# The second batch's token-mixing sums without x; x added when the sums are emptied; queues reordered

**Trace summary.** How to read it: one execution, slowest core, us unless ns; L and a number is a source line. 1 busy time by engine, 2 the same in 40 slices (tenths; PEclk the granted TensorE clock), 3 DMA queues, 4 the chain that set the end, 5 groups by cost and what they waited for, 6 DMA issues and landing times.

```text
span 581.7 us, 8720 instructions
## 1 busy us (share of the span) xinstructions
PE 566.3 (97%) x3401; PEld 468.0 (80%) x3401; DVE 272.5 (47%) x560; ACT 218.2 (38%) x525; POOL 232.8 (40%) x255
## 2 busy tenths in 40 slices
PE   7989999999999999999989999999999999999997
PEld 4767778888888889999758888888888888888885
DVE  6999979966575464454637510233101133111112
ACT  5888865635252245043566532321101111111010
POOL 7899998534334242832558754501000002000000
PEclk9999999999999999999989999999999999999999
DMA  8999011221000016000021442201000001000002
GB/s 197 271 223 272 4 56 49 63 89 36 2 2 0 2 46 195 31 0 1 2 70 39 115 138 77 68 1 72 1 0 1 1 1 54 20 0 1 0 1 73
DMA packets 10057, 33.10 MB, mean 57 GB/s; under 512 B 1424, under 2 KB 2064, under 8 KB 10000
## 3 DMA queue, kind: packets, MB, share of 16 engines
q1 hardware_dynamic: 9216, 30.58, 18.9%
q0 software_dynamic: 480, 1.57, 0.7%
q10 hardware_dynamic: 320, 0.39, 0.2%
HBM read 29.39 MB, written 3.15 MB: 56 GB/s over the span
## 4 chain that ended last, share of the span: by engine, by line
PE 77%; DVE 11%; issue 4%; DMA 3%; ACT 2%; POOL 2%; ACTq 0%; DVEq 0%; POOLq 0%
PE banks L1191 75%; DVE e_sb L940 3%; DMA stage<-dft_s 2%; DVE pt_own L968 2%; DVE pt_prev L969 1%; PE banks L1380 1%; PE banks L1279 1%; DMA q_in<-qT 1%; DVE wch_lo L346 1%; DVE cs_lo L346 0%; DVE u L1184 0%; POOL fold_f L651 0%; POOL fold_f L655 0%; ACTq L703 0%; DVE both L1068 0%
## 5 line engine op out<-in xcount | busy, mean ns | idle before, releaser
L1170 DVE SCALAR_TENSOR_TENSOR h_lo<-banks,h_hi 128x512 fp32r<-128x512 f32 x48 | 33.2, 691 | 187.6 <-ACT h_hi L908 187.6
L908 ACT ACTIVATE h_hi<-banks 128x512 fp32r<-128x512 f32 x48 | 28.7, 597 | 200.7 <-PE banks L1191 200.7
L1191 PE MATMUL banks<-w_hi,h_hi 128*128 128x512 f32 x192 | 75.7, 394 | 0.0
L1191 PE MATMUL banks<-un_hi,w_hi 128*128 128x512 f32 x192 | 75.2, 392 | 0.0
L1191 PE MATMUL banks<-un_lo,w_hi 128*128 128x512 f32 x192 | 75.0, 390 | 0.0
L1191 PE MATMUL banks<-w_lo,h_hi 128*128 128x512 f32 x192 | 74.9, 390 | 0.0
L1191 PE MATMUL banks<-un_hi,w_lo 128*128 128x512 f32 x192 | 74.8, 390 | 0.0
L1191 PE MATMUL banks<-w_hi,h_lo 128*128 128x512 f32 x192 | 74.8, 389 | 0.0
L340 POOL TENSOR_TENSOR w_lo<-stage_mlp,w_hi 128x512 fp32r<-128x512 f32 x32 | 41.6, 1323 | 34.3 <-ACT w_hi L326 34.3
L1191 PE MATMUL banks<-tok_hi,z_hi 128*128 128x512 f32 x192 | 50.3, 343 | 0.5 <-issue 0.5
L1191 PE MATMUL banks<-tok_lo,z_hi 128*128 128x512 f32 x192 | 50.0, 342 | 0.0
(11 more groups left out here) (174 smaller groups left out, 1157.5 us busy)
## 6 DMA issues: line engine op xcount, KB each, us to landing
stage_mlp<-w SPq DMA_DIRECT2D x16, 512.0 KB, 3.5
v_sb<-v SPq DMA_DIRECT2D x8, 576.0 KB, 21.1
stage<-w_tok SPq DMA_DIRECT2D x6, 768.0 KB, 5.1
k_in<-kT SPq DMA_DIRECT2D x14, 198.0 KB, 14.6
q_in<-qT SPq DMA_DIRECT2D x14, 192.0 KB, 16.0
stage<-dft_s SPq DMA_DIRECT2D x3, 768.0 KB, 4.4
out<-u SPq DMA_DIRECT2D x5, 256.0 KB, 2.0
stage<-w_theta SPq DMA_DIRECT2D x2, 512.0 KB, 10.9
```

The costliest lines, as they stand in the source:

```text
L908: nc.scalar.activation(h_hi[:, g % 3], bank[UP_BANK[g % 3]][:], ACT.Relu).then_inc(hhi_done, 1)
L1170: nc.vector.scalar_tensor_tensor(out=h_lo[:, g % 3], in0=bank[UP_BANK[g % 3]][:], scalar=0.0, in1=h_hi[:, g % 3].bitcast(F32), op0=ALU.max ...
L1191: return pe.matmul(o, lhsT, rhs, start=start, stop=stop, skip_group_check=True)
```

**Timings so far.**

| what | value |
|---|---|
| median of 3 runs | 584.01 us |
| the profiled execution's own time | 583.45 us |
| span of its trace | 581.7 us |
| TensorE matmul busy | 566.3 us (97%) |
| VectorE busy | 272.5 us (47%) |
| ScalarE busy | 218.2 us (38%) |
| GpSimd busy | 232.8 us (40%) |
| mean granted TensorE clock | 0.996 |
| chain that ended last | PE 77%, DVE 11%, issue 4%, DMA 3%, ACT 2%, POOL 2% |
| GpSimd weight splits, L340, 128x512 | 32, mean 1323 ns |

**Reference program.**

```python
theta = x @ w_theta
zr, zi = x * np.cos(theta), x * np.sin(theta)
y = einsum('ts,bsd->btd', w_tok_r, zr) + einsum('ts,bsd->btd', w_tok_i, zi)
u = x + y                                  # the mixing sums, batch b of 2
x2 = u + np.maximum(u @ w_ch, 0.0)
mixed = np.real(fft(fft(x2, axis=1), axis=2))
u2 = x2 + mixed
un = (u2 - mean) / sqrt(var + 1e-6)
out = u2 + np.maximum(un @ w_ch1, 0.0) @ w_ch2
```

**Modification.** For the second batch `begin_sums` is gone: its first `mix` step starts the banks itself. A new tile `x_whole`, in the place of the second batch's x_lo, holds x_hi + x_lo, added by GpSimd in six parts during the last three mixing steps. When the sums are emptied, VectorE adds PSUM to it, ScalarE rounds the result from SBUF, and VectorE takes the rest after later channel tiles. The parts of u are emptied in another order. In the transform, the parts of the token spectrum are computed and read in another order, the second batch's zero row goes to bank 2 instead of 7, the first two `turn_un` come after `tokens(3)` together, and the statistics, the first MLP weight splits and the normalisation are reordered on ScalarE and VectorE.

```diff
@@ -112,6 +112,7 @@
 
         x_hi = [at(f"x_hi{b}", A + b * 2 * SZ_X, [P, ND, S], F32R) for b in range(B)]
         x_lo = [at(f"x_lo{b}", A + b * 2 * SZ_X + SZ_X, [P, ND, S], F32R) for b in range(B)]
+        x_whole = at("x_whole", A + 3 * SZ_X, [P, ND, S])
         A1 = A + 4 * SZ_X
         wth_hi = at("wth_hi", A1, [P, ND, D], F32R)
         wth_lo = at("wth_lo", A1 + SZ_W, [P, ND, D], F32R)
@@ -350,13 +352,11 @@
 
         def u_part(i):
 
-
-            if i < ND:
-                return bank[i][:], lambda x, b: x[b][:, i, 0:512]
-            d = 2 * (i - ND)
-            return bank[i][:].rearrange("p (d t) -> p d t", d=2), lambda x, b: x[b][:, d:d + 2, 512:S]
-
-
+            d = (0, 0, 1, 2, 2, 3)[i]
+            if i in (1, 4):
+                return (bank[4 + d // 2][:].rearrange("p (d t) -> p d t", d=2),
+                        lambda x, b: x[b][:, d:d + 2, 512:S])
+            return bank[d][:], lambda x, b: x[b][:, d, 0:512]
 
         LAG_TURN, LAG_PV = 3, 5
         LAG_ROUND_X = 4
@@ -387,15 +387,20 @@
         PARTS = 5
         EARLY, AHEAD = 2, 3
         UP_BANK = (6, 4, 5)
-        UN_AFTER = {2: (0,), 3: (1,), 4: (2, 3)}
+        ZERO_BANK = (7, 2)
+        UN_AFTER = {3: (0, 1), 4: (2, 3)}
         UN_NEXT = NF - TC
+
+        def part_of(i):
+
+            return ((0, 0), (0, 1), (1, 1), (1, 0), (2, 0))[i]
 
         def spec_part(b, i):
 
             o = bank[((0, 1, 6, 7, 0), (6, 2, 4, 7, 6))[b][i]]
             if i == PARTS - 1:
                 return o[0:1, 0:TOK], mid_hi[b][0:1], mid_lo[b][0:1]
-            d, cs = i // 2, i % 2
+            d, cs = part_of(i)
             return o[:, 0:(TOK, HALF_S)[cs]], spec_hi[b][cs][:, d], spec_lo[b][cs][:, d]
 
         def slot(t, mirror):
@@ -613,6 +618,12 @@
                                         ALU.subtract).then_inc(zlo_i, 1)
                 if t == 0:
                     whole_x(3)
+                if t >= B * NS - 3:
+                    pool.wait_ge(theta_mm, B * NS)
+                    for i in range(2 * (t - B * NS + 3), 2 * (t - B * NS + 4)):
+                        _, at_u = u_part(i)
+                        nc.gpsimd.tensor_tensor(at_u([x_whole], 0), at_u(x_hi, 1).bitcast(F32),
+                                                at_u(x_lo, 1).bitcast(F32), ALU.add).then_inc(whole_done, 1)
 
             for i in range(B * NH):
                 nc.gpsimd.iota(token_of[:, i:i + 1], pattern=[[0, 1]], base=i // NH * S + S - i % NH * P,
@@ -635,7 +646,7 @@
                 if i == 0:
                     pool.wait_ge(mixed_mm, B * NS)
                 if b and c == 0:
-                    pool.wait_ge(ulo_done, U_PARTS + m + 1)
+                    pool.wait_ge(ulo_done, U_PARTS + (1, 3, 4, 6)[m])
                 elif b:
                     pool.wait_ge(ulo_done, 2 * U_PARTS)
                 nc.gpsimd.tensor_tensor(y, x_hi[b][:, m, cols].bitcast(F32), x_lo[b][:, m, cols].bitcast(F32),
@@ -787,11 +798,14 @@
                         split_hi(act, first["dft_s"] + kt)
                 if s == 0 and b == 1 or t == B * NS - 1:
                     bb = b - 1 if t < B * NS - 1 else b
-                    act.wait_ge(mixed_mm, NS * (bb + 1))
+                    if bb == 0:
+                        act.wait_ge(mixed_mm, NS)
                     for i in range(U_PARTS):
                         src, at_u = u_part(i)
+                        if bb:
+                            act.wait_ge(sum_done, i + 1)
+                            src = at_u([x_whole], 0)
                         nc.scalar.copy(at_u(x_hi, bb), src).then_inc(uhi_done, 1)
-
 
             def copy_tokens(q):
                 b, m = q // NH, q % NH
@@ -834,7 +848,7 @@
                     act.wait_ge(zero_mm, b + 1)
                     if b:
                         act.wait_ge(u2_done, 2)
-                    row = bank[7][0:1]
+                    row = bank[ZERO_BANK[b]][0:1]
                     nc.scalar.copy(mixed_zero[0:1, 0:HALF_D].rearrange("p (i e) -> p i e", e=2), by_freq(row[:, 0:HALF_D]))
                     nc.scalar.copy(mixed_zero[0:1, HALF_D:HALF_D + 1], row[:, HALF_D:HALF_D + 1])
                     nc.scalar.copy(mixed_zero[0:1, D - 1:HALF_D:-2], row[:, P:HALF_D])
@@ -886,12 +900,12 @@
             round_spec(1, 1)
             square_rows(0)
             round_spec(1, 2)
+            square_rows(1)
             round_spec(1, 3)
-            split_hi(act, first["mlp"])
+            deviation(0)
             round_spec(1, 4)
-            square_rows(1)
-            deviation(0)
-            split_hi(act, first["mlp"] + 1)
+            for f in range(EARLY):
+                split_hi(act, first["mlp"] + f)
             for t in range(2, B * NH):
                 copy_parts(t)
                 for m in UN_AFTER.get(t, ()):
@@ -1045,16 +1059,28 @@
                     split_lo(dve, first["dft_d"])
                     for kt in range(NH):
                         split_lo(dve, first["dft_s"] + kt)
-                if s == 0 and b == 1 or t == B * NS - 1:
-                    bb = b - 1 if t < B * NS - 1 else b
+                if s == 0 and b == 1:
                     for i in range(U_PARTS):
-                        if t == B * NS - 1 and i == ND:
-                            dve.wait_ge(mixed_mm, B * NS)
+                        src, at_u = u_part(i)
+                        dve.wait_ge(uhi_done, i + 1)
+                        nc.vector.tensor_tensor(at_u(x_lo, 0), src, at_u(x_hi, 0).bitcast(F32),
+                                                ALU.subtract).then_inc(ulo_done, 1)
+                if t == B * NS - 1:
+                    dve.wait_ge(mixed_mm, B * NS)
+                    for i in range(U_PARTS):
+                        if i == 2:
                             ch_tile(0)
                         src, at_u = u_part(i)
-                        dve.wait_ge(uhi_done, bb * U_PARTS + i + 1)
-                        nc.vector.tensor_tensor(at_u(x_lo, bb), src, at_u(x_hi, bb).bitcast(F32),
-                                                ALU.subtract).then_inc(ulo_done, 1)
+                        u = at_u([x_whole], 0)
+                        dve.wait_ge(whole_done, i + 1)
+                        nc.vector.tensor_tensor(u, src, u, ALU.add).then_inc(sum_done, 1)
+
+            def rest_u(i):
+
+                _, at_u = u_part(i)
+                dve.wait_ge(uhi_done, U_PARTS + i + 1)
+                nc.vector.tensor_tensor(at_u(x_lo, 1), at_u([x_whole], 0), at_u(x_hi, 1).bitcast(F32),
+                                        ALU.subtract).then_inc(ulo_done, 1)
 
             def sum_tokens(q):
@@ -1128,6 +1154,9 @@
 
             for i in range(1, 2 * ND + 1):
                 ch_tile(i)
+                if 2 <= i < 2 + U_PARTS // 2:
+                    rest_u(2 * i - 4)
+                    rest_u(2 * i - 3)
             for q in range(NH):
                 sum_tokens(q)
                 ch_tile(2 * ND + 1 + q)
@@ -1143,8 +1172,8 @@
             rest_fold(NH)
             sum_tokens(NH + 2)
             rest_spec(0, 3)
+            rest_spec(0, 4)
             rest_fold(NH + 1)
-            rest_spec(0, 4)
             rest_fold(NH + 2)
             sum_rows(0)
             rest_spec(1, 0)
@@ -1152,12 +1181,12 @@
             sum_rows(1)
             for i in range(2, PARTS):
                 rest_spec(1, i)
-            normalise(0, 0)
-            normalise(0, 1)
             for m in range(TC):
+                normalise(0, m)
+                if m >= 2:
+                    rest_un(0, m - 2)
+            for m in range(2, TC):
                 rest_un(0, m)
-                if m < 2:
-                    normalise(0, m + 2)
             sum_rows(2)
             sum_rows(3)
@@ -1299,42 +1328,23 @@
                 if sl == DUOS + LAG_TURN:
                     angles(1)
 
-            def begin_sums(b, first_half=False):
+            def begin_sums(first_half):
 
                 if first_half:
                     pe.wait_ge(eye_rounded, 1)
                     pe.wait_ge(reduce_step, 1)
                     pe.wait_ge(xtok_copied, 1)
                     pe.wait_ge(unpacked, DUOS)
-                def long_part(d):
-                    if b:
-                        pe.wait_ge(ulo_done, U_PARTS * (b - 1) + d + 1)
-                    elif d == 2:
-                        pe.wait_ge(xtok_copied, 2)
-                        pe.wait_ge(reduce_step, 4)
+                    for d in range(ND):
+                        for hl, x in enumerate((x_hi, x_lo)):
+                            mm(bank[4 + d // 2][:, d % 2 * 256:d % 2 * 256 + 256], eye_r[:], x[0][:, d, 512:S],
+                               start=(hl == 0 and d % 2 == 0))
+                else:
+                    pe.wait_ge(xtok_copied, 2)
+                    pe.wait_ge(reduce_step, 4)
+                for d in (0, 1) if first_half else (2, 3):
                     for hl, x in enumerate((x_hi, x_lo)):
```

(50 more changed lines are left out.)

**After the run.** New time over old: 1.0073, so slower.

The changed kernel takes 587.61 us (median of 20 runs, 583.23 to 588.72); the kernel before takes 582.83 us (median of 20 runs, its first three included). The ratio is 1.0073 with a 95% interval of 1.0059 to 1.0086: the change makes the kernel slower by 0.7%. The profiled execution, at 588.64 us near the slow end of the 20, has a span of 586.8 us against 581.7.

What follows compares the result with a forecast made beforehand. TensorE (PE), busy 97% of the span, was taken as the bound. The terms 2.9 + 2.4 + 0.9 + 1.4 + 0.5 + 0.3 - 1.5 = 6.9 us took 584.0 to 577.1; forecast 577.3 us, range 575.0 to 581.0.

Steps and rivals of the forecast that it cites:

- The added work: Second batch's token mixing: six adds on GpSimd and six on VectorE run beside PE and should not show.
- the 0.7 us wait for the first channel tile: PE's wait at the start of channel mixing: perhaps half of it should go, counted as 0.3 us of gain.
- Removed matmuls: Second batch's sixteen identity matmuls before the first mixing matmul: held only by PE's queue, all 2.9 us should come off.
- Waits of the transform: Transform: gains of 2.4 us (first normalised rows), 0.9 (zero row's copy), 1.4 (no clock drop) and 0.5 (spec_lo).
- Given back at the fourth hidden tile: MLP: PE arrives about 5 us sooner, GpSimd's weight splits move only some 3 us; 1.5 us of new waiting.
- The strongest way to no gain: GpSimd falls further behind, PE waits some 4 us for weight splits, clock drops again: gain about 1 us, 583 us.
- A further delay of the emptying: Emptying of the sums: a further delay, on top of late weight splits and the clock drop, would make it 585 us.

**Why the prediction was wrong.**

The prediction was 577.3 us with a range of 575.0 to 581.0, 6.9 us of gain by its sum; the kernel took 587.61 us, 4.8 us more than the kernel before (582.83).

**Main cause.** Of the six GpSimd adds that build x_hi + x_lo, the first four were put ahead of products (x times the sine, of steps 10 and 11) on which PE's later work hangs. The adds stand in GpSimd's queue behind the work of steps 9 to 11 and first wait for the last angles, so the imaginary z product of step 10 started at 203.15 us instead of 196.0. From z the delay goes on by queue order to the rounding and split of w_ch (channel weights), the staging buffers, and the loads of the transform's tables: the last table came 3.0 us later although PE came 2.6 us sooner. About 1.1 of the 3.0 us was added on the way, where VectorE's splits of w_ch took 4.21 instead of 3.12 us beside the last two adds. VectorE must split these tables before it reaches the first channel tile. With the first four adds moved behind the z products, and nothing else changed, the kernel took 580.1 us, 7.5 us less, while the adds themselves ran at almost the same times.

**What doubled it.** Late as they were, the table splits fell under GpSimd's sums of x_hi + x_lo for the channel tiles. One split, with both inputs in SBUF, took 6.87 us instead of 0.96, held through the rest of eight back-to-back GpSimd operations. Holding the sums back until the last split was done returned 3.0 us (584.6 us) with the adds where the change had put them. With the adds moved, holding the sums back as well gained nothing (581.2 us). In the changed kernel PE waited 7.8 us for the first channel tile (0.7 before), then ran at half clock for some 3 us; the channel mixing took 45.9 us instead of 37.3.

**The step that failed.** "The added work (six adds on GpSimd, six on VectorE) runs beside PE and should not show." The added work was weighed by its busy time, for which the engines did have room, and not by its place in an in-order queue nor by the semaphore it waits on. The same oversight is in the remark that of the 0.7 us wait for the first channel tile about half would go: it assumed that the chain of table loads moves up with PE. That wait had shown that this chain already ended last at that place, with no slack; any delay of z or of the tables had to come out at the end. So the term of the sum for this place was +0.3 us of gain and came out as 8.5 us of loss.

**Removed matmuls, predicted 2.9 us: right.** The mixing stretch went from 140.1 to 137.2 us.

**Waits of the transform, predicted 2.4 + 0.9 + 1.4 + 0.5 = 5.2 us: right, measured 4.7.** The stretches of the folds and tokens shortened by 0.6 and 4.1 us, and the granted clock is 1.00 from 300 to 320 us. The waits it named are gone, that of 0.5 us for spec_lo too; the new order brought 0.5 us of waiting for un_lo and 0.2 us for mid_lo, which the sum did not have.

**Given back at the fourth hidden tile, predicted 1.5 us: right in kind, too small.** PE waited 1.9 us for that weight split. After the wait the clock fell, which the prediction had among its risks but not in the sum. Windows of the changed kernel (us, busy time of PE, PEld, DVE, ACT, POOL, granted clock, DMA share, GB/s):

```profile
326.00:328.00 2.00, 2.00 (x8) 1.56 (x7) 1.97 (x3) 0.00 (x0) 2.00 (x2) 0.70 0.64 201
328.00:330.00 2.00, 2.00 (x6) 1.60 (x5) 1.42 (x2) 0.96 (x2) 0.80 (x1) 0.50 0.49 92
```

In all the MLP took 3.8 us more; in traces with the same wait and no fall of the clock it was 2.0 to 2.2 us. The reordering alone, on the kernel before, showed the same 3.8 us and gained only 1.5 us in all (581.2 us). With the fourth split moved ahead of the last mixed rows, on top of the moved adds, the wait was gone and the MLP took 266.15 us, as in the kernel before; the kernel took 576.8 us (4 runs, on a chip where the kernel before took 582.7), about the time predicted for the change.

**The strongest way to no gain** was named as GpSimd's weight splits falling behind by 4 us. The right engine, but the wrong place: GpSimd's queue cost 8.5 us some ninety microseconds earlier. "A further delay of the emptying" was added for 585 us without saying what would delay it.

Sum by the stages: 0.3 (start) - 2.9 + 8.5 - 0.6 - 4.1 + 3.8 = 5.0 us; the spans differ by 5.1, the rest is rounding.

**What to carry to other kernels.**

Work given to an idle engine is free only at its place in the queue: ask for each new instruction what it waits for, and which chain stands behind it on that engine, and put it into a gap in which the engine waits anyway. A short wait that PE already shows (0.7 us here) marks a chain without slack; taking time from PE ahead of it moves the need forward, and the chain must be followed back to its first link before a gain is counted. When two changes travel together, cost each one's give-back too: here the reordering and the lighter sums each had a gain of 3 to 5 us; in GpSimd's queue the first lost most of its own and the second more than it had.

**What the runs showed of the hardware.**

A VectorE instruction with both inputs in SBUF can be held by a stream of GpSimd instructions that read SBUF for far longer than one of them. The third such split of this table took 1.71 us in the kernel before, 1.84 with the adds moved and 1.12 with the fourth weight split moved as well, against 0.96 alone: at most about one GpSimd operation's hold. In the changed kernel one took 6.87 us, past the ends of seven GpSimd operations of about 1 us. VectorE's operations that read PSUM and SBUF kept to 0.68 us beside the same stream in the kernel before. The Trainium skill, SBUF — State Buffer, sections Who interferes with whom and Summary: rules for kernel authors, says that such an instruction contends with a GpSimd instruction that reads SBUF, and that of such a pair whoever issues second blocks until the first is finished. The trace agrees on the pair and on the block, and goes further: being next in line did not give VectorE the turn when the next GpSimd instruction followed at once. What decides the turn was not found. The place in the running GpSimd operation alone does not: the held split began 0.68 us into one, the mild ones 0.12, 0.97 and, for the mildest (1.12 us), 0.73 us into theirs. In the mild cases a following GpSimd sum took about 1.74 instead of 1.0 us, so there it was GpSimd that gave way; in the changed kernel none of the eight did, at 7.69 us together.

The granted clock fell from 1.00 to 0.50 while PE idled 7.8 us for the first channel tile. It also fell to 0.50 in the changed kernel after a wait of 1.9 us for a weight split, and in the trace of the reordering alone it was 0.62 over 322 to 326 us, after the same wait. In three others with that wait, of 1.8 to 1.9 us (adds moved, sums held back, both edits), it stayed at 1.00 from 300 to 340 us. These runs do not settle when a short wait costs the clock.
